# Attention stage of a fused attention, expert and MLP kernel: constants made inside the first block, first head's row maxima over three banks at once, second head's transposes between them

### What is the reference?

```python
# q, k, v: (4, 8, 1152, 64), 32 heads in all
q_pool = q.reshape(B, H, S // 2, 2, D).mean(axis=3)
scores = scale * np.matmul(q_pool, k.transpose(0, 1, 3, 2))
scores = scores - np.max(scores, axis=-1, keepdims=True)
attn = np.exp(scores)
attn = attn / (np.sum(attn, axis=-1, keepdims=True) + 1e-09)
return np.matmul(attn, v).astype(np.float32)
```

### What was edited?

The three instructions that make the identity go into the attention block, at the head of GpSimd's work. The query load of head 0 is issued by ScalarE instead of SyncE. Head 0's maxima become five steps: three matmuls of 384 columns into three banks, and one reduction over all three, in two sets of three banks (those that the scores and the old maxima use otherwise). The four-tile key turn of head 1 stands between the fourth and the fifth step. TensorE waits for the identity alone, and for the padding only later. Some work of GpSimd, ScalarE and VectorE is put in another order.

```diff
+            return psum[:, 3 * (t % 2) * BANK:3 * (t % 2 + 1) * BANK].rearrange(
+                "p (c k) -> p c k", c=3)[:, :, 0:PIECE]
...
-                sp.dma_start(q_raw[u][:, 0:QT - 1, :],
...
+                if h > 0:
+                    load_q(sp, h)
...
+            nc.gpsimd.memset(ident[:, :], 0.0).then_inc(made, 1)
+            pool.wait_ge(made, 1)
+            nc.gpsimd.affine_select(out=ident[:, :], in_=ident[:, :], compare_op=ALU.not_equal,
...
+            nc.gpsimd.tensor_copy(ident_r[:, :], ident[:, :]).then_inc(made, 1)
...
+            copy_k_hi(0)
             split_q_lo(pool, nc.gpsimd, 1)
-            copy_k_hi(0)
...
+            def wide_maxima(t):
+                if t == 0:
+                    pe.wait_ge(qa_copied, 1)
+                    pe.wait_ge(turn_freed, keys_before["kc", 0] + 1)
+                if t >= 2:
+                    pe.wait_ge(wide_reduced, t - 1)
+                for c in range(3):
+                    mm = nc.tensor.matmul(wide(t)[:, c, :], qT[0][:, t * P:(t + 1) * P],
+                                          kT[0][:, c * PIECE:(c + 1) * PIECE],
+                                          start=True, stop=True)
+                mm.then_inc(wide_filled, 1)
...
-            pe.wait_ge(padded, PADS)
+            pe.wait_ge(made, 3)
             turn_keys(0, "ka", range(0, 4))
             turn_queries(0)
             turn_keys(0, "kb", range(4, 8))
             turn_keys(0, "kc", [KT - 1])
-            for at in range(len(PIECES)):
-                max_piece(0, at)
+            for t in range(QT - 1):
+                wide_maxima(t)
             turn_keys(1, "ka", range(0, 4))
+            wide_maxima(QT - 1)
             turn_queries(1)
             turn_keys(1, "kb", range(4, 8))
+            pe.wait_ge(padded, PADS)
             turn_q_lo_m(0)
...
+            load_q(act, 0)
...
+            copy_q_lo_m(0)
             cast_keys(2)
             cast_queries(2)
-            copy_keys(1, "ka")
-            copy_queries(1)
-            copy_keys(1, "kb")
-            copy_q_lo_m(0)
...
+            def wide_maxima(t):
+                dve.wait_ge(wide_filled, t + 1)
+                nc.vector.tensor_reduce(part_max[0][:, t, :], wide(t), AX.X, ALU.max
+                                        ).then_inc(wide_reduced, 1)
...
-            dve.wait_ge(padded, PADS)
+            dve.wait_ge(q_padded, 2)
             pool_queries(dve, nc.vector, 0)
...
-            for at in range(len(PIECES)):
-                max_piece(0, at)
+            for t in range(QT):
+                wide_maxima(t)
+            dve.wait_ge(padded, PADS)
             maximum(0)
```

More of the change, by code:

```diff
@@ L95, in max_no @@
     def max_no(h, n):
-        return h * MAX_USES + n
+        return h * MAX_USES + n - len(PIECES)
     ctx = ExitStack()
@@ L131, in attention, with wide @@
         psum = ctx.enter_context(nc.psum_tensor("psA", [P, 8 * BANK], F32))
+        def wide(t):
+            return psum[:, 3 * (t % 2) * BANK:3 * (t % 2 + 1) * BANK].rearrange(
+                "p (c k) -> p c k", c=3)[:, :, 0:PIECE]
         scores = [psum[:, 2 * n * BANK:2 * (n + 1) * BANK].rearrange("p (a c) -> p a c", a=2)
@@ L139, in attention @@
         v_loaded = [sem(f"v_loaded{u}") for u in range(2)]
+        made = sem("constants_made")
+        q_padded = sem("queries_padded")
+        wide_filled = sem("wide_maxima_filled")
+        wide_reduced = sem("wide_maxima_reduced")
         padded = sem("padding_written")
@@ L167, in attention, with load_q @@
         block = ctx.enter_context(nc.Block())
-        PADS = 10
+        PADS = 8
+        def load_q(eng, h):
+            u = h % 2
+            q_h = q_v[h:h + 1, :, :].rearrange("o r c -> (o r) c")
+            eng.dma_start(q_raw[u][:, 0:QT - 1, :],
+                          q_h[0:(QT - 1) * P, :].rearrange("(t p) c -> p t c", p=P)
+                          ).then_inc(kq_loaded[u], 16)
+            eng.dma_start(q_raw[u][0:LAST, QT - 1, :], q_h[(QT - 1) * P:SQ, :]
+                          ).then_inc(kq_loaded[u], 16)
         @block.sync
@@ L177, in load_kq @@
                     sp.wait_ge(pooled, h - 1)
-                hs = slice(h, h + 1)
-                sp.dma_start(k_raw[u][:, :, :], k_v[:, hs, :, :]).then_inc(kq_loaded[u], 16)
-                q_h = q_v[hs, :, :].rearrange("o r c -> (o r) c")
-                sp.dma_start(q_raw[u][:, 0:QT - 1, :],
[L182 to L185, removed]
+                sp.dma_start(k_raw[u][:, :, :], k_v[:, h:h + 1, :, :]).then_inc(kq_loaded[u], 16)
+                if h > 0:
+                    load_q(sp, h)
             def load_v(h):
@@ L250, in add_tiles @@
                                             ).then_inc(part_summed, 1)
+            nc.gpsimd.memset(ident[:, :], 0.0).then_inc(made, 1)
+            pool.wait_ge(made, 1)
+            nc.gpsimd.affine_select(out=ident[:, :], in_=ident[:, :], compare_op=ALU.not_equal,
+                                    fill=1.0, base=0, pattern=[[-1, P]],
+                                    channel_multiplier=1).then_inc(made, 1)
+            pool.wait_ge(made, 2)
+            nc.gpsimd.tensor_copy(ident_r[:, :], ident[:, :]).then_inc(made, 1)
+            pool.wait_ge(made, 3)
             for u in range(2):
@@ L257, in _ @@
             pool.wait_ge(padded, PADS)
+            pool.wait_ge(q_padded, 2)
             pool_queries(pool, nc.gpsimd, 1)
             split_k_lo(pool, nc.gpsimd, 1)
+            copy_k_hi(0)
             split_q_lo(pool, nc.gpsimd, 1)
-            copy_k_hi(0)
             pool_queries(pool, nc.gpsimd, 2)
@@ L316, in turn_q_lo_m @@
                     n = max_no(h, use)
-                    pe.wait_ge(max_freed[n % 2], n // 2)
+                    if n >= 2:
+                        pe.wait_ge(max_freed[n % 2], n // 2)
                     turn_to(maxes[n % 2].bitcast(F32R), [q_lo_m[h % 2][:, t, :] for t in tiles]
                             ).then_inc(max_filled, 1)
+            def wide_maxima(t):
[9 more added lines that the diff above has]
+                mm.then_inc(wide_filled, 1)
             def max_piece(h, at):
@@ L509, in _ @@
                 cast_queries(h)
+                copy_keys(h, "ka")
+                copy_queries(h)
+                copy_keys(h, "kb")
                 if h == 0:
-                    copy_keys(0, "ka")
-                    copy_queries(0)
-                    copy_keys(0, "kb")
                     copy_keys(0, "kc")
+            copy_q_lo_m(0)
             cast_keys(2)
             cast_queries(2)
-            copy_keys(1, "ka")
-            copy_queries(1)
-            copy_keys(1, "kb")
-            copy_q_lo_m(0)
             for h in range(HEADS):
@@ L546, in max_piece @@
                                         AX.X, ALU.max).then_inc(max_freed[n % 2], 1)
+            def wide_maxima(t):
+                dve.wait_ge(wide_filled, t + 1)
+                nc.vector.tensor_reduce(part_max[0][:, t, :], wide(t), AX.X, ALU.max
+                                        ).then_inc(wide_reduced, 1)
             def maximum(h):
                 u, n = h % 2, max_no(h, len(PIECES) - 1)
-                dve.wait_ge(max_freed[n % 2], n // 2 + 1)
+                if h == 0:
+                    dve.wait_ge(wide_reduced, QT)
+                else:
+                    dve.wait_ge(max_freed[n % 2], n // 2 + 1)
                 nc.vector.tensor_reduce(q_lo_m[u][:, :, D], part_max[u][:, :, :], AX.X, ALU.max,
@@ L598, in _ @@
             for u in range(2):
-                nc.vector.memset(q_raw[u][LAST:P, QT - 1, :], 0.0).then_inc(padded, 1)
+                nc.vector.memset(q_raw[u][LAST:P, QT - 1, :], 0.0).then_inc(q_padded, 1)
+            for u in range(2):
                 nc.vector.memset(q_lo_m[u][:, :, D:2 * D].bitcast(F32), 0.0).then_inc(padded, 1)
@@ L602, in _ @@
             nc.vector.memset(group_sums[:, SQ // BLOCK:], 0.0).then_inc(padded, 1)
+            dve.wait_ge(made, 2)
             by_group = ident[:, :].rearrange("p (g i) -> p g i", i=BLOCK)
@@ L1630, in build @@
         ident_r = ctx.enter_context(nc.sbuf_tensor("ident_r", [P, P], F32R))
[L1631 to L1642, removed]
         CHUNK = 3
```

### Where does the old version spend its time?

One profiled execution on the slowest core, in us unless ns is written; L12 is line 12 of the kernel. 1 busy time (PEld: TensorE's weight loads), 2 busy tenths in 40 slices (PEclk: granted clock), 3 DMA queues, 4 the chain that ended last, 5 costly groups with the idle time before them and its releaser, 6 DMA issues. The chain is left out here.

```text
span 1211.8 us, 19536 instructions
## 1 busy us (share of the span) xinstructions
PE 1146.5 (95%) x7232; PEld 959.3 (79%) x7232; DVE 662.4 (55%) x1497; ACT 544.5 (45%) x1131; POOL 508.0 (42%) x482
## 2 busy tenths in 40 slices
PE   6999999989999999978898989889999999999998
PEld 4777777767777777767777777569898989899896
DVE  4788877867888888736656666744120212112120
ACT  4666666556666666535555656633020201111010
POOL 5788899998888888643222323210000000000000
PEclk9999999999999999989999999989999999999999
DMA  8111111221111111030000001123100101010000
GB/s 201 56 57 57 57 53 50 60 60 58 57 58 58 57 56 34 13 139 1 1 1 31 10 18 49 41 94 110 31 23 1 53 1 52 0 52 0 27 1 27
DMA packets 47559, 54.56 MB, mean 45 GB/s; under 512 B 10992, under 2 KB 29424, under 8 KB 46960
## 3 DMA queue, kind: packets, MB, share of 16 engines
q1 hardware_dynamic: 47472, 53.42, 14.3%
HBM read 43.97 MB, written 9.44 MB: 44 GB/s over the span
## 5 line engine op out<-in xcount | busy, mean ns | idle before, releaser
L545 DVE TENSOR_REDUCE part_max<-psA 128x1 f32<-128x384 f32 x480 | 258.3, 556 | 67.7 <-PE psA L331 45.4
L496 ACT ACTIVATE pT<-psA 128x576 f32<-128x576 f32 x288 | 187.4, 652 | 166.3 <-PE psA L350 157.4
L249 POOL TENSOR_TENSOR pT<-pT 128x576 f32<-128x576 f32 x160 | 229.8, 1437 | 26.3 <-ACT pT L496 4.1
L331 PE MATMUL psA<-kT,qT 128*128 128x384 f32 x480 | 174.5, 388 | 11.5 <-DVE part_max L545 11.0
L364 PE MATMUL psA<-pT,v_raw 128*64 128x288 f32 x1152 | 153.8, 412 | 0.0
L1584 ACT ACTIVATE hid_hi<-psC 128x384 fp32r<-128x384 f32 x96 | 47.2, 492 | 198.8 <-PE psC L1509 198.6
L341 PE MATMUL psA<-qT,kT 128*128 128x288 f32 x576 | 133.3, 313 | 0.4 <-ACT pT L496 0.4
L1603 DVE SCALAR_TENSOR_TENSOR hid_lo<-psC,hid_hi 128x384 fp32r<-128x384 f32 x96 | 53.5, 558 | 138.3 <-ACT hid_hi L1584 138.2
L350 PE MATMUL psA<-qTm,kT 128*128 128x288 f32 x576 | 124.0, 297 | 0.2 <-ACT qTm L482 0.2
L331 PEld LDWEIGHTS psA<-kT,qT 128*128 128x128 f32 x480 | 88.1, 193 | 40.1 <-DVE part_max L545 21.3
L364 PEld LDWEIGHTS psA<-pT,v_raw 128*64 128x64 f32 x1152 | 76.9, 136 | 53.4 <-issue 6.8
(11 more groups left out here) (158 smaller groups left out, 1934.5 us busy)
## 6 DMA issues: line engine op xcount, KB each, us to landing
k_raw<-in_k SPq DMA_DIRECT2D x32, 288.0 KB, 3.0
v_raw<-in_v SPq DMA_DIRECT2D x32, 288.0 KB, 2.8
q_raw<-in_q SPq DMA_DIRECT2D x32, 256.0 KB, 3.3
w_raw<-in_moe_w_ch SPq DMA_DIRECT2D x1, 4096.0 KB, 12.5
u_rows<-x_all SPq DMA_DIRECT2D x16, 256.0 KB, 2.0
w_raw<-in_moe_w_ch SPq DMA_DIRECT2D x16, 256.0 KB, 2.7
u_first<-u_rows SPq DMA_DIRECT2D x3, 768.0 KB, 4.6
u_second<-u_rows SPq DMA_DIRECT2D x3, 768.0 KB, 4.7
```

The costliest lines, as they stand in the source:

```text
L249: nc.gpsimd.tensor_tensor(pT[:, KT, :], pT[:, KT, :], pT[:, j, :], ALU.add).then_inc(part_summed, 1)
L331: nc.tensor.matmul(maxes[n % 2][:, 0:PIECE], qT[h % 3][:, t * P:(t + 1) * P], kT[u][:, c * PIECE:(c + 1) * PIECE], start=True, stop=True). ...
L496: nc.scalar.activation(pT[:, j, :].rearrange("p (a c) -> p a c", a=2), scores[n % 2][:, :, 0:HALF], ACT.Exp, scale=0.5 * float(D) ** -0.5) ...
L545: nc.vector.tensor_reduce(part_max[u][:, t, c:c + 1], maxes[n % 2][:, 0:PIECE], AX.X, ALU.max).then_inc(max_freed[n % 2], 1)
```

### What were the times without the change?

| | value |
|---|---|
| time, median of 3 | 1211.34 us (1210.85 to 1211.72) |
| profiled execution | 1213.53 us, span 1211.8 us |
| mean granted TensorE clock | 0.985 |
| TensorE busy | 1146.5 us (95%) |
| VectorE busy | 662.4 us (55%) |
| ScalarE busy | 544.5 us (45%) |
| GpSimd busy | 508.0 us (42%) |
| maxima, `L331` matmul 128x384, 480 times | mean 388 ns |
| maxima, `L545` reduce 128x384, 480 times | mean 556 ns |

### Did it help?

Run time stayed within half a per cent, down by 0.29%.

The changed kernel takes 1210.07 us (median of 20 runs, 1207.29 to 1212.54). The kernel before, run beside it, takes 1213.6 us (median of 20, 1209.7 to 1216.91). The ratio is 0.9971, with a 95% interval of 0.996 to 0.9982. That is 3.5 us of 1213.6, and 2.2 to 4.9 us by the interval: a small gain, and most likely over 0.2%. The profiled execution of the changed kernel took 1209.7 us with a span of 1207.9 us (before: 1213.53 and 1211.8 us).

What follows compares the result with a forecast made beforehand. One head running alone ahead of the loop was taken as latency-bound, with TensorE busy behind it, so savings carry through: 1.9 (start) + 2.5 (maxima) + 0.3 (clock) = 4.7 us; 1211.3 - 4.7 = 1206.6 us, range 1204.2 to 1208.8.

Steps and rivals of the forecast that it cites:

- the starting value: Time of the kernel before, taken as 1211.3 us, from which the predicted saving of 4.7 us was subtracted.
- The start: First loads ahead of the head loop: issue near 0.8 us instead of 2.31, queries on a second queue; counted 1.9 us.
- the second queue: Head 0's queries issued on another queue: some 0.5 us less until they land, before a deduction for sharing.
- a sharing of the transfer engines: At the first loads: sharing takes a part of the some 0.5 us that the second queue saves.
- The maxima: Head 0's maxima on VectorE: five reductions of 1.35 us, maximum about 1.8 us earlier; with the turn 2.5 us together.
- the turn of `q_lo_m`: Behind head 0's maximum: came 0.9 us after it behind head 1's turns; moving one saves some 0.7 us.
- ScalarE's two casts: Two casts of head 2, some 1.4 us, ahead of the first exponential: delay it 0.4 us, hardly felt by TensorE.
- The clock: TensorE starts at its lower clock; denser work may raise it sooner, worth up to 2 us, counted as 0.3.
- The way to slower: New order leaves a gap, TensorE at its lower clock some 10 us more: 1212.5 us; chance of slower 0.03.

### Why was the prediction right on the gain and wrong on the time?

The forecast was 1206.6 us (range 1204.2 to 1208.8), 4.7 us faster. Measured were 1210.07 us, 3.5 us faster. The direction holds, and 4.7 us lies within the interval of 2.2 to 4.9 us. The time lies outside the range. Two steps of the prediction failed: the starting value from which the sum was taken, and the term for the earlier start of the loads. The other terms held.

**The main cause of the measured gain** is the first head's maxima, taken over three banks at once, and the new order of the turns around them. With fifteen single-bank maxima and the old orders put back, and only the new start kept (the identity made inside the block, head 0's queries issued by ScalarE), the stretch from the first cast to the first product with the values took 25.34 us, as in the kernel before. With the wide maxima and the new orders alone it took 21.28 us, and in the full change 22.52 us, so 2.8 of the 3.42 us that the full change is ahead at that product come from there. The other 0.6 us are the earlier cast. Both lie in front of a TensorE that is busy for 25.97 of 26 us, and 3.53 us were still there at the end of attention. This split is one of profiles. In whole times the two halves, 2.4 us (ratio 0.998, 0.9961 to 1.0) for the maxima and orders and 1.5 us (0.9988, 0.9975 to 1.0001) for the start, are too near to each other and to nothing to rank them. The wide reductions and the new orders were not run apart from each other.

**The starting value was off: the first failed step.** The sum was subtracted from 1211.3 us, the median of three runs that lay within 0.9 us. Over 20 runs beside the changed kernel the same kernel had a median of 1213.6 us and spread from 1209.7 to 1216.91 us. Two later sets of 34 and 23 runs had 1213.98 and 1213.85 us, and the profiled execution, known when the prediction was made, took 1213.53 us. That makes 2.3 us of the 3.5 us by which the time was missed; with the right sum and this starting value (1211.3 - 3.5 = 1207.8 us) the forecast would still have been 2.3 us short. One source of such spread shows in a pair of traces: the changed kernel, and the same kernel with head 3's loads issued ahead of the expert weights, behave alike up to a wait of 1.67 us near 280 us and then differ by 1.3 us through TensorE's clock alone. The range, 4.6 us wide, is narrower than the 7.2 us over which executions of the kernel before spread.

**The start was mis-sized: the second failed step.** The step counted 1.9 us: 1.5 us of earlier issue and about 0.4 us net for the second queue. The profile had 0.60 us, which is the whole of what the sum had too much at the first values (4.7 against 3.4 us). The issue did come 1.57 us earlier, but the transfers did not land so much sooner. With everything that SyncE issues behind them (head 1's keys and queries, then the values) held back until head 0's keys and queries had landed, the cast started at 4.70 us instead of 5.81 us, so sharing the transfer engines with these loads costs 1.1 us. The prediction had named a sharing of the transfer engines and given it a part of 0.5 us. The second queue brought nothing: with the queries in SyncE's queue the cast came at 5.69 us. Part of the mis-sizing is also a lucky profile of before: with the same issues at 2.31 us the cast came at 6.41, 6.75 and 7.41 us in three kernels, and with the first issue at 0.74 us at 5.54, 5.69, 5.78 and 5.81 us in four. By the means of these, 6.86 and 5.71 us, the start brought about 1.2 us rather than 0.60, still well under 1.9. Why the first loads land later in some executions than in others, with the same issues, stays open.

**The maxima were sized well.** The step had a reduction of 1152 elements at 1.35 us; it took 1.36. It had the maximum 1.8 us earlier by the maxima alone; that was 1.55 us (2.15 less the 0.60 of the start). It had 0.7 us from the turn of `q_lo_m`; that was 0.75 us.

**ScalarE's two casts** of head 2, now ahead of the first exponential, were forecast to delay it by 0.4 us and to cost TensorE next to nothing. The exponential started 0.94 us behind the start of its matmuls (21.79 and 22.73 us), against 0.86 us before, and no wait of TensorE for it shows in the changed kernel.

**The clock**, raised sooner by denser work, was counted as 0.3 us, with up to 2 us possible. Between the turn of `q_lo_m` (2.90 us ahead) and the first values (3.42 us ahead) 0.5 us were gained, as matmuls of 384 columns took 0.34 us from 24.3 us on, against 28.4 us before. In the kernel with the wide maxima and the new orders but the old start this stretch took 7.05 us instead of 8.21, 1.2 us less, because TensorE was at its higher clock from 21 us on. With the wide maxima and the new orders, the way from the cast to the values took 21.28 and 21.30 us in two profiles without the new start, and 22.52 to 22.71 us in four with it: there the earlier start cost a part of what the clock gave. The cause of that stays open.

**The way to slower** was a gap that keeps TensorE at its lower clock some 10 us longer, priced at 1212.5 us. (Ten us at half speed cost 5 us, not 5.7, and a loss of 1 us from 1211.3 gives 1212.3; neither bears on the outcome.) In the changed kernel's profile none appeared. With head 1's loads held back it did, and in a later place: TensorE was idle for 3.45 us near 40 us, then ran 5 us at a granted clock of 0.50, and the kernel took 1213.51 us, no faster than before (ratio 0.9995).

### What carries over to other kernels?

A head start at the front of a pipeline lasts only as far as the next engine or load that is just in time. Find these first: here a lead of 0.92 us more ended in a stall of 3.45 us, and the stall in a lower TensorE clock. To bring the first data in sooner, issue less beside it rather than issue it on another queue, and check what the loads held back will delay. And take the baseline from as many runs as the result: three runs that agree within 0.9 us stood 2.3 us off the median of twenty.

### What was not expected of the hardware?

- The same loads, first issued at 2.31 us by the same instructions, let the first cast start at 6.41, 6.75 and 7.41 us in three kernels.
- VectorE's addition of two SBUF tiles (128x576) takes 0.76 us with GpSimd idle and 2.02 us with GpSimd's two-input operations beside it.
- With one order of work on TensorE, the turn of `q_lo_m` ran in 0.60 us in some kernels and 0.85 us in another: the level of the clock in the first 25 us differs from profile to profile. The granted clock reads 1.00 from 16 to 21 us in the changed kernel all the same, while its matmuls run at the lower level; in these profiles only the durations tell, ahead of the first fall. A fall behind it is shown: 0.70 between 21 and 25 us in the changed kernel with head 3's loads early.
